# Attention, expert layer and gated MLP on one core: the load queue reordered, two pair sums on VectorE, two MLP weight steps loaded earlier

**Profiler page.** One profiled execution on the slowest core, in us unless ns is written; L12 is line 12 of the kernel. 1 busy time (PEld: TensorE's weight loads), 2 busy tenths in 40 slices (PEclk: granted clock), 3 DMA queues, 4 the chain that ended last, 5 costly groups with the idle time before them and its releaser, 6 DMA issues.

```text
span 639.1 us, 9852 instructions
## 1 busy us (share of the span) xinstructions
PE 587.5 (92%) x3052; PEld 498.8 (78%) x3053; DVE 297.7 (47%) x686; ACT 252.6 (40%) x554; POOL 70.9 (11%) x128
## 2 busy tenths in 40 slices
PE   5887999943799999999997999999999999999995
PEld 4687899942588888888885888888888888888884
DVE  7455666766724622552235444344334344444431
ACT  4554677632524422442133333334333344333321
POOL 5530220001110111011000000002000001100002
PEclk9988999975989999999997999999999999999998
DMA  9797122114751551024125333334433223423301
GB/s 254 166 252 211 48 54 67 50 36 165 259 191 45 172 173 50 33 74 154 35 76 174 85 96 97 99 98 151 114 98 97 91 79 98 163 89 93 98 17 66
DMA packets 97771, 71.41 MB, mean 112 GB/s; under 512 B 33744, under 2 KB 82896, under 8 KB 97744
## 3 DMA queue, kind: packets, MB, share of 16 engines
q1 hardware_dynamic: 94544, 60.52, 32.4%
q0 software_dynamic: 3200, 10.55, 4.7%
HBM read 61.30 MB, written 9.75 MB: 111 GB/s over the span
## 4 chain that ended last, share of the span: by engine, by line
PE 78%; SPq 8%; DMA 4%; DVE 4%; issue 2%; ACT 1%; DVEq 0%; POOL 0%; POOLq 0%; ACTq 0%
PE bank L1130 10%; PE bank L1132 10%; PE bank L1131 10%; PE bank L1141 5%; PE bank L1143 5%; PE bank L1142 5%; PE bank L1076 4%; PE bank L1078 4%; PE bank L1077 4%; PE bank L1057 3%; PE bank L1055 3%; PE bank L1056 3%; SPq L367 3%; PE bank L888 3%; PE bank L1064 2%
## 5 line engine op out<-in xcount | busy, mean ns | idle before, releaser
L1477 DVE TENSOR_TENSOR hid<-bank,sig 128x512 f32<-128x512 f32 x36 | 24.9, 692 | 138.5 <-PE bank L1132 138.5
L1141 PE MATMUL bank<-w_hi_o,hid_hi 128*128 128x512 f32 x144 | 57.1, 397 | 3.9 <-DVE hid_lo L1481 3.9
L1143 PE MATMUL bank<-w_hi_o,hid_lo 128*128 128x512 f32 x144 | 57.0, 396 | 0.0
L1142 PE MATMUL bank<-w_lo_o,hid_hi 128*128 128x512 f32 x144 | 57.0, 396 | 0.0
L1130 PE MATMUL bank<-x_hi,w_hi_g 128*128 128x512 f32 x144 | 56.5, 392 | 0.0
L652 ACT ACTIVATE probs<-probs,neg_max 128x184 f32<-128x184 f32 x96 | 42.2, 440 | 35.6 <-DVE neg_max L1243 35.6
L1132 PE MATMUL bank<-x_hi,w_lo_g 128*128 128x512 f32 x144 | 56.1, 389 | 0.0
L1131 PE MATMUL bank<-x_lo,w_hi_g 128*128 128x512 f32 x144 | 56.0, 389 | 0.0
L1130 PE MATMUL bank<-x_hi,w_hi_v 128*128 128x512 f32 x144 | 56.0, 389 | 0.0
L1131 PE MATMUL bank<-x_lo,w_hi_v 128*128 128x512 f32 x144 | 56.0, 389 | 0.0
L1132 PE MATMUL bank<-x_hi,w_lo_v 128*128 128x512 f32 x144 | 56.0, 389 | 0.0
(11 more groups left out here) (210 smaller groups left out, 1197.2 us busy)
## 6 DMA issues: line engine op xcount, KB each, us to landing
stage_g<-in_moe_w_gate_dram SPq DMA_DIRECT2D x36, 256.0 KB, 3.2
stage_v<-in_moe_w_val_dram SPq DMA_DIRECT2D x36, 256.0 KB, 3.6
stage_o<-in_moe_w_out_dram SPq DMA_DIRECT2D x36, 256.0 KB, 2.6
w_raw<-in_moe_w_dram SPq DMA_DIRECT2D x6, 1024.0 KB, 5.2
w_raw<-in_moe_w_dram SPq DMA_DIRECT2D x3, 2048.0 KB, 9.8
y_tokens<-y_cur POOLq DMA_DIRECT2D x13, 256.0 KB, 2.3
q_in<-in_q_dram SPq DMA_DIRECT2D x12, 256.0 KB, 3.1
k_raw<-in_k_dram SPq DMA_DIRECT2D x16, 192.0 KB, 3.9
```

The lines of the kernel that those rows point to most:

```text
L1141: pe.matmul(bank[2 + t][:, :], hid_hi[u][:, rows], w_hi[u][2][:, :], start=start, stop=False)
L1142: pe.matmul(bank[2 + t][:, :], hid_hi[u][:, rows], w_lo[u][2][:, :], start=False, stop=False)
L1143: last = pe.matmul(bank[2 + t][:, :], hid_lo[u][:, rows], w_hi[u][2][:, :], start=False, stop=stop)
```

**Old kernel.**

| what | value |
|---|---|
| time, median of 3 runs | 642.53 us (642.38 to 643.28) |
| profiled execution: its time, its span | 640.76 us, 639.1 us |
| granted TensorE clock, mean | 0.964 of full speed |
| PE busy | 587.5 us (92%) |
| DVE, ACT, POOL busy | 297.7 us (47%), 252.6 us (40%), 70.9 us (11%) |
| DMA moved | 71.41 MB, mean 112 GB/s |

**Reference program.**

```python
def _attn_ref(q, k, v):                       # block 32, window 16
    k_sum = k.reshape(B, H, nb, block, D).max(axis=3)
    v_sum = v.reshape(B, H, nb, block, D).mean(axis=3)
    scores_l = scale * np.matmul(q, k.transpose(0, 1, 3, 2))
    mask_l = np.abs(pos[:, None] - pos[None, :]) < window
    scores_s = scale * np.einsum('bhsd,bhnd->bhsn', q, k_sum) + np.log(block)
    scores_all = np.concatenate([np.where(mask_l, scores_l, -1e9), scores_s], axis=-1)
    a = np.exp(scores_all - np.max(scores_all, axis=-1, keepdims=True))
    a = a / (np.sum(a, axis=-1, keepdims=True) + 1e-09)
    return np.matmul(a, np.concatenate([v, v_sum], axis=2))

def _moe_ref(x, w_gate, w_output_gate, w1, w2):   # x 1536 x 512, 8 experts, F 1024
    logits = x @ w_gate
    e_idx = np.argmax(logits, axis=1)
    gate_w = softmax(logits)[np.arange(N), e_idx]
    eom = 1.0 / (1.0 + np.exp(-(x @ w_output_gate)))
    for e in range(E):
        mask = e_idx == e
        h = np.maximum(x[mask] @ w1[e], 0.0)
        out[mask] = gate_w[mask, None] * eom[mask, e, None] * (h @ w2[e])

def _moe2_ref(x, w_gate, w_val, w_out):           # 512 -> 1536 -> 512
    gate = 1.0 / (1.0 + np.exp(-(x @ w_gate)))
    return gate * (x @ w_val) @ w_out
```

**Modification.** The q tiles 2 and 3 are issued before and after the rest of V of batch 0, and every later q tile stands first in its turn of the loop over tiles, two tiles earlier than before. The loads of K, of the pairs and of V of batch 1 are spread over that loop (n = 0 to 3), K's half units are turned in tiles 2 to 4 instead of 1 to 3, and steps 0 and 1 of the MLP are loaded in turns 6 and 7. VectorE adds the pairs 0 and 1 of batch 0, GpSimd pair 2, each pair has a semaphore of its own, and TensorE sums them in two parts. ScalarE waits at its start for the zeroed q_t alone. Steps 2 and 3 of the MLP are loaded ahead of the wait for the last y.

```diff
-        K_UNITS = {1: {1: 0, 2: 1, 4: 2}, 2: {1: 3, 2: 4, 4: 5}, 3: {1: 6, 2: 7}}
+        K_UNITS = {2: {1: 0, 2: 1, 4: 2}, 3: {1: 3, 2: 4, 4: 5}, 4: {1: 6, 2: 7}}
...
+            def load_next_q(n):
+
+                sp.wait_ge(q_turned, n - 1)
+                load_q(n)
...
             load_v(0, range(4), v_first_loaded)
             load_q(1)
-            load_v_rest(0)
+            load_next_q(2)
+            load_v_rest(0, range(4))
+            load_v(TB - 1, (1, 3), v_loaded[0])
+            load_next_q(3)
             sp.dma_start(wgo[:, :, 0:E], w_gate.rearrange("(k p) e -> p k e", p=P)).then_inc(gates_loaded, 16)
             sp.dma_start(wgo[:, :, E:2 * E], w_out_gate.rearrange("(k p) e -> p k e", p=P)).then_inc(gates_loaded, 16)
-
-            sp.wait_ge(q_turned, 1)
-            load_q(2)
             sp.wait_ge(k_parted, HP)
-            for hp in range(HP):
+            for hp in range(HP // 2):
                 load_k(1, hp)
-            load_pairs(1)
-            sp.wait_ge(q_turned, 2)
-            load_q(3)
-            sp.wait_ge(v_zeroed, 6)
-            load_v(TB, range(4), v_loaded[1])
-            load_v_rest(1)
-            sp.wait_ge(q_turned, 3)
-            load_q(4)
...
-            load_step(None, 0, 0)
-            load_step(None, 1, 1)
             for n in range(NT):
-                if 4 < n + 2 < NT:
-
-                    sp.wait_ge(q_turned, n + 1)
-                    load_q(n + 2)
-
+                if n + 4 < NT:
+                    load_next_q(n + 4)
+                if n == 0:
+                    for hp in range(HP // 2, HP):
+                        load_k(1, hp)
+                if n == 1:
+                    load_pairs(1)
+
+                    sp.wait_ge(v_zeroed, 6)
+                    load_v(TB, range(4), v_loaded[1])
+                if n == 2:
+                    load_v_rest(1, (0, 1))
+                if n == 3:
+                    load_v_rest(1, (2, 3))
+                    load_v(2 * TB - 1, (1, 3), v_loaded[1])
+                if n in (6, 7):
+                    load_step(None, n - 6, n - 6)
                 sp.wait_ge(x_ready, n + 1)
                 sp.dma_start(x_dram[n * P:(n + 1) * P, 0:DM], x_tile[n % 2][:, :]).then_inc(x_stored[n % 2], 16)
...
             for tg in range(TG):
                 done = sp.value_load(table[0:1, T_DONE + tg:T_DONE + tg + 1], min_val=NT - 4 * (TG - 1 - tg), max_val=NBLK)
+                if tg == TG - 1:
+                    for m in (2, 3):
+                        sp.wait_ge(gv_lo, 2 * m - 2)
+                        load_step(m, m, m % 2)
                 sp.wait_ge(y_stored, 16 * done)
                 sp.sem_inc(waited, 1)
                 load_y(tg)
             for tg in range(TG):
-                with sp.Fori(1 if tg == 0 else 0, NF // 2) as j:
+                with sp.Fori(2 if tg == 0 else 0, NF // 2) as j:
...
-            add_pairs(0)
+            add_pairs(0, (2,))
...
-            act.wait_ge(pads_made, PADS)
+            act.wait_ge(q_zeroed, 2)
             qt_copy(0, 0)
...
-            for g in range(4):
+            for g in range(3):
                 exps(g, g, 0)
+            vsum_copy(0)
+            exps(3, 3, 0)
             qt_copy(1, 1)
-            vsum_copy(0)
...
-            for g in range(3):
-
+            for g in range(2):
                 pe.wait_ge(kall_ready, 3 * (g + 1))
-                if g == 2:
-
-                    pe.wait_ge(max_done, 1)
                 scores(0, g, 0)
+
+            pe.wait_ge(kt_copied, 2 * HP)
+            pe.wait_ge(mean_made, 1)
+            sum_v(0, (0, 1))
+            pe.wait_ge(kall_ready, 9)
+            pe.wait_ge(max_done, 1)
+            scores(0, 2, 0)
             turn_probs(0, 0)
             turn_probs(1, 1)
+            sum_v(0, (2,))
             pe.wait_ge(kall_ready, 3 * HP)
             scores(0, 3, 0)
-
             turn_q(1, 1, 16)
-
-            pe.wait_ge(kt_copied, 2 * HP)
-            pe.wait_ge(mean_made, 1)
-            sum_v(0)
...
-            for hp in range(3):
+            def add_pairs(i):
+                dve.wait_ge(pair_loaded[i], 16)
+                dve.tensor_tensor(v_pair[:, i, :, 0, :], v_pair[:, i, :, 0, :], v_pair[:, i, :, 1, :], ALU.add)\
+                    .then_inc(pair_added[i], 1)
+
+            part_k(0)
+            for b in range(B):
+                dve.memset(v_first[0:WINDOW, b * TB, :, :], 0.0).then_inc(v_zeroed, 1)
+                dve.memset(v_last[64:96, b * TB + TB - 1, :, :], 0.0).then_inc(v_zeroed, 1)
+            for hp in range(1, 3):
                 part_k(hp)
             sum_keys(0)
             part_k(3)
-            for m in range(1, HP):
+            for m in range(1, HP - 1):
                 sum_keys(m)
+            add_pairs(0)
+            sum_keys(HP - 1)
+            add_pairs(1)
```

More of the change, by code:

```diff
@@ L209, in attention_moe_gated_mlp @@
         pair_loaded = [sem(f"pair_loaded{i}") for i in range(TB // 2)]
-        pair_added = sem("pair_added")
+        pair_added = [sem(f"pair_added{i}") for i in range(TB // 2)]
+        q_zeroed = sem("q_zeroed")
         q_loaded = [sem(f"q_loaded{i}") for i in range(2)]
@@ L308, in x2_bank @@
             return bank[(6, 7, 0, 1)[kk] if tg == 0 else 6 + kk % 2]
-        PADS = 11
+        PADS = 9
         V_REST = 4 * HP + 2
-        K_UNITS = {1: {1: 0, 2: 1, 4: 2}, 2: {1: 3, 2: 4, 4: 5}, 3: {1: 6, 2: 7}}
+        K_UNITS = {2: {1: 0, 2: 1, 4: 2}, 3: {1: 3, 2: 4, 4: 5}, 4: {1: 6, 2: 7}}
         def kt_bank(m, half):
@@ L319, in kt_bank @@
                 return bank[4 + 2 * (m % 2) + half]
-            return bank[7] if 2 * (m - HP) + half in (K_UNITS[1][4], K_UNITS[2][4]) else bank[3]
+            return bank[7] if 2 * (m - HP) + half in (K_UNITS[2][4], K_UNITS[3][4]) else bank[3]
         block = ctx.enter_context(nc.Block())
@@ L357, in load_v, with load_v_rest @@
                         sp.dma_start(dst[row0 + lo:row0 + hi, :, :], v_eo[b, eo, lo:hi, :, :]).then_inc(signal, 16)
-            def load_v_rest(b):
+            def load_v_rest(b, parts):
                 n0 = b * TB
[L361 to L368, removed]
+                for i, (dst, eo, row, tiles) in enumerate(((v_first[:, n0 + 1:n0 + TB, :, :], 0, P - WINDOW, TB - 1),
+                                                           (v_mid[0:SE, n0 + 1:n0 + TB - 1, :, 0:D], 0, 2 * P - WINDOW, TB - 2),
+                                                           (v_mid[KE:P, n0 + 1:n0 + TB, :, D:2 * D], 1, P - WINDOW, TB - 1),
+                                                           (v_last[0:SO, n0 + 1:n0 + TB - 1, :, :], 1, P + KM - WINDOW, TB - 2))):
+                    if i in parts:
+                        for a in range(HP):
+                            src = v_eo[b, eo, row:row + tiles * P, a, :].rearrange("(t p) d -> p t d", p=P)
+                            sp.dma_start(dst[:, :, a, :], src[0:dst.shape[0], :, :]).then_inc(v_loaded[b], 16)
+            def load_next_q(n):
+                sp.wait_ge(q_turned, n - 1)
+                load_q(n)
             load_q(0)
@@ L484, in _ @@
             for i in range(2):
-                pool.memset(q_t[i][:, :, :], 0.0).then_inc(pads_made, 1)
+                pool.memset(q_t[i][:, :, :], 0.0).then_inc(q_zeroed, 1)
                 pool.memset(k_all[:, :, i * TB, 0:WINDOW], 0.0).then_inc(pads_made, 1)
@@ L533, in part_k, with add_pairs @@
                     .then_inc(k_parted, 1)
-            def add_pairs(b):
-                for i in range(TB // 2):
+            def add_pairs(b, parts):
+                for i in parts:
                     pool.wait_ge(pair_loaded[i], 16 * (b + 1))
-                    pool.tensor_tensor(v_pair[:, i, :, 0, :], v_pair[:, i, :, 0, :], v_pair[:, i, :, 1, :], ALU.add).then_inc(pair_added, 1)
+                    pool.tensor_tensor(v_pair[:, i, :, 0, :], v_pair[:, i, :, 0, :], v_pair[:, i, :, 1, :], ALU.add)\
+                        .then_inc(pair_added[i], 1)
             def lay_out(m):
@@ L589, in _ @@
                 lay_out(m)
-            add_pairs(1)
+            add_pairs(1, range(TB // 2))
             spread(1)
@@ L698, in _ @@
             tile(0, 0, first=True)
-            tile(1, 1, units=K_UNITS[1])
+            tile(1, 1)
             tile(2, 0, units=K_UNITS[2])
             tile(3, 1, units=K_UNITS[3])
-            tile(4, 0)
+            tile(4, 0, units=K_UNITS[4])
             vsum_copy(1)
@@ L876, in turn_q, with sum_v @@
                 last.then_inc(q_turned, 1)
-            def sum_v(b):
-                for i in range(TB // 2):
-                    pe.wait_ge(pair_added, b * (TB // 2) + i + 1)
+            def sum_v(b, parts):
+                for i in parts:
+                    pe.wait_ge(pair_added[i], b + 1)
                     last = pe.matmul(bank[7][:, :], mean_w[:, 16 - 8 * i:16 - 8 * i + P],
                                      v_pair[:, i, :, 0, :], start=(i == 0), stop=(i == TB // 2 - 1))
-                last.then_inc(vsum_made, 1)
```

(28 more changed lines are left out.)

**After the run.** The edit saved 2.5% of the run time.

The changed kernel takes 626.83 us (median of four runs, 625.36 to 629.11) against 642.9 us before (four runs, 642.38 to 645.02): a ratio of 0.9754, with a 95% interval of 0.9731 to 0.9776. The profiled execution took 625.36 us with a span of 623.7 us, 15.4 us less than before, at a mean granted clock of 0.973 against 0.964.

A forecast was written before the change was run, and what follows sets the result against it. TensorE and SyncE's load queue bound the kernel until about 75 us, then TensorE alone. Attention's 8.8 us and the MLP's 6.5 us give 15.3 us, so 642.5 becomes 627.3 us, range 622.5 to 633.

The forecast's parts named there:

- attention part: Attention, ahead of the MLP: a gain of 6.3 + 1.5 + 2 + 1 - 2 = 8.8 us.
- x_tile wait: In attention: TensorE's 1.5 us wait for x_tile, whose store stood behind SyncE's queue, goes away.
- earlier V sums: In attention: moving two pair sums off GpSimd lets the V sums finish earlier, gaining 1 us.
- low clock: In attention: two 4 us windows at clock 0.80 and 0.75 after the waits, counted as a 2 us gain.
- new waits: In attention: later gate weights and batch 1 pair sums behind the last K units cost about 2 us.
- MLP part: First to_out of the MLP: early loading removes a 3.9 us wait and 2.6 us of clock loss, 6.5 us.
- q waits: In attention: 6.3 us of TensorE waits for q tiles queued behind V, and K and V of batch 1, go away.
- The other side: Tiles 2 to 5: late batch 1 K and V, three 3 us stalls, near 644 us; chance of slower 0.02.

**Why the prediction was right, and where its steps missed.**

The time was forecast at 627.3 us and measured at 626.83. The forecast was a gain of 15.3 us (taken off 642.5 us this is 627.2); the profiled span fell by 15.4 us, and the medians by 16.1. Not every step was right. In the attention part two gains did not come (the x_tile wait and the earlier V sums), while the low clock gave more and the new waits cost less than forecast; that these errors nearly cancelled was luck.

**The main cause, in two parts.** The first MLP output step waited 3.9 us for the split of weights that were loaded only after the last wait for y, and it then ran at the low clock. Loading them earlier took both away: with these loads late again and all else as in the changed kernel the time was 634.72 us against 626.83, by the ratios to the kernel before 7.1 us. The rest is in attention, and nearly all of it was given by one thing: in SyncE's program neither the q tiles nor the stores of x stand behind loads that are needed later. The kernel before with q tiles and two x stores moved, and nothing else, took 633.41 us, 8.7 us less than its 642.1 (9.4 by the ratio, 0.9853). By the ratios the two parts are 7.1 and 9.4 us, each known to about 2 us, and the whole change is 15.8 us: they add up to it within that, and leave nothing that could be told from zero for the pair sums and for the spreading of K and V.

By the turn of the last x tile the attention part is 8.4 us in the trace of the changed kernel (132.93 to 124.51 us). The same code up to that point, in the kernel with the late MLP loads, reached this turn at 126.22 us, a gain of 6.7 us. Of the difference 1.6 us are a low clock behind the wait for x_tile near 60 us, which came in the one execution and not in the other, so the 8.4 us against a forecast of 8.8 is in part the luck of that execution.

**MLP part, right.** The prediction had 3.9 us for the wait of the first output step and 2.6 us for the low clock behind it. Between the first gate product and the first output step the traces show 14.95 us before and 10.88 after, 4.1 us, and from there to the end 297.0 and 294.4 us, 2.6 us.

**q waits, right in size, incomplete in cause.** The prediction said that 6.3 us of q waits lie in the place of q in the queue and go away. They went. But it took the q order for the cause of the gain, and moving q alone made the kernel 3.7 us slower (646.13 against 642.44 us). TensorE then stood 12.5 us for x_tile of the third tile. With two x buffers that tile could not be written before the first store had landed, and SyncE reached this store only at 57.8 us, 2.0 us later than in the kernel before. With the two stores moved and the q tiles left where they were the time did not change either (ratio 1.0009, 0.9988 to 1.0030), but there q tile 4 was issued 1.6 us later, behind a store, and the q waits grew from 6.3 to 9.0 us, so the stores by themselves were not measured. Two limits of one queue stood close to each other: the q waits had slowed TensorE until the late store hardly showed. The change in question moved both, since its loop over tiles issues each store between groups of loads. The prediction put the store down as 1.5 us, which is what was seen of it, and not the 12.5 us that stood behind the q waits.

**x_tile wait, wrong.** The prediction had this 1.5 us wait go with the late store. It stayed, as 1.9 us one tile later. In the kernel before, the timeline of VectorE had a second reason beside the store:

```profile
58.87 0.95 DVE L1211 TENSOR_REDUCE k_sum<-k_all 128x24 f32<-128x768 f32 x1 [1.59 <-ACT k_all L619]
59.74 0.16 DVE L1255 TENSOR_SCALAR row_eps<-row_sum 128x8 f32<-128x8 f32 x1
59.94 0.20 DVE L1257 RECIPROCAL row_inv<-row_eps 128x8 f32<-128x8 f32 x1
60.27 0.69 DVE L1263 TENSOR_TENSOR x_tile<-bank,row_inv 128x512 f32<-128x512 f32 x1
```

The reciprocal ended at 60.14 us and x_tile began at 60.27, so without the store it could have come about 0.1 us earlier. The maximum of K keys (k_sum), which needs ScalarE's copy of the half unit of K turned behind the fourth pair of heads, held it as well. In the changed kernel it is the only holder: x_tile of the fourth tile starts at 60.65 us, right behind a reciprocal that ends at 60.61. With no half unit behind the fourth pair the wait vanished from the trace, and the time stayed (625.66 us), since three waits for q_t of up to 0.5 us came in its place.

**Pair sums, wrong.** The prediction gave 1 us for the earlier sums of V. The first outputs do start 1.75 us earlier (22.35 to 20.60 us), but the next scores start at 23.27 us instead of 23.38. VectorE's two sums of 0.68 us each stand ahead of its first minimum, which starts at 15.73 us instead of 14.71, and ScalarE copies q_t last, so TensorE waits 1.5 us for it. With the pair sums back on GpSimd the kernel took 628.28 us, and the turn of the first x tile came 0.3 us later, no later than in another trace that has the sums on VectorE (32.84 and 32.85 us). By the traces the step is worth nothing that stands out of their scatter; the times alone do not exclude 1.5 us.

**New waits, half of the forecast.** The prediction charged 2 us for gate weights that come later and for pair sums of batch 1 that stand behind the last K units. The gate weights cost 1.0 us, issued until 28.4 us instead of 26.4. The pair sums of batch 1 caused no wait. Their six matmuls on TensorE took 3.00 us instead of 2.79, but the same code took 2.79 us in the kernel with the late MLP loads, so these 0.2 us belong to this one trace.

**Low clock in attention, too small.** The prediction counted 2 us, from the mean clock of two windows of 4 us. The low clock reached past both: 0.55 from 42 to 44 us and 0.64 from 56 to 58 us. Tile 1 fell from 13.01 to 8.07 us between turns of x: 2.28 us of that are the q wait, 1.0 us the three half units of K that moved to later tiles (0.33 us each), and the remaining 1.6 us low clock. Tile 2 fell by 5.14 us, of which 2.39 are q, 1.51 x_tile and 1.2 clock. That makes about 2.9 us of low clock, as what is left of the two differences. With the smaller new waits it made up for most of the two steps that failed. In this trace the terms are q 6.3, low clock 2.9, x_tile -0.4, pair sums 0.1 and new waits -1.2, 7.7 us together of the measured 8.4. Of the other 0.7 us, 0.5 are a wait for q_t at 69.31 us in the kernel before, which the changed kernel does not have and the prediction did not name.

**The other side.** The prediction named late K and V of batch 1 as the way to end slower, with VectorE's two sums adding 2.5 us ahead of the first softmax. No such wait shows in the changed kernel, and the first minimum came 1.0 us later. The slow case that exists, q early and the stores late (646.13 us), was not named.

In SyncE's queue a store waits for its tile, and what is written behind it waits too: in the kernel before, the fourth x tile was written until 69.91 us, its store was issued at 69.94 and the q tile written behind it at 70.30, 3.4 us after TensorE had finished with the q tile before. This agrees with the page "DMA: Bandwidth & Descriptors" of the Trainium skill, which says in its section "Anatomy of one DMA", for DMAs issued by GpSimd, that a semaphore wait is made by the issuing sequencer before the dispatch, and that the DMA engines wait for none.

The issues themselves also add up. Eight v_mid loads of 80 KB took 4.59 us to issue, about 0.6 us each with 2.6 us to land, and SyncE was issuing loads until 55.7 us. The same page of the Trainium skill, in "Issuing engines are not separate DMA queues", calls the sequencer's time to start a DMA "usually small relative to the DMA itself"; here one issue was about a fifth of its DMA. Which of the two held the queue up, the issuing or the DMA engines, is not shown: from 42 to 44 us, while these eight were being issued, the DMA share was 1.07, at 240 GB/s.

**What to carry to other kernels.**

In a queue that one engine fills in program order, list for each entry when it is needed, stores included: a store frees a buffer, and its deadline is that of the next writer of this buffer. Before moving one late transfer up, look for the next limit that its wait hides: a small wait just behind a large one can be the visible end of a wait many times its size. A load behind a wait that it does not need should be moved ahead of it. Count for this not only the wait but also the low clock behind it, here 3.9 and 2.6 us.

**What the runs showed of the hardware that was not expected.**

**The same wait can end with a low clock or not.** The changed kernel and the same kernel with MLP steps 2 and 3 loaded late again are the same program up to the MLP. In both, TensorE waits 1.9 us for x_tile near 60 us. The windows of the changed kernel behind it:

```profile
62.00:64.00 2.00, 2.00 (x19) 2.00 (x17) 1.47 (x9) 1.63 (x6) 0.00 (x0) 1.00 0.74 168
64.00:66.00 2.00, 2.00 (x19) 2.00 (x18) 0.55 (x3) 1.48 (x6) 0.45 (x2) 1.00 0.62 193
```

and those of the kernel with late MLP loads:

```profile
62.00:64.00 2.00, 2.00 (x12) 2.00 (x11) 0.98 (x6) 1.31 (x6) 0.00 (x0) 0.59 0.70 157
64.00:66.00 2.00, 2.00 (x11) 2.00 (x11) 0.86 (x5) 0.96 (x4) 0.00 (x0) 0.55 0.67 185
```

From this turn of x to the next turn of q it took 5.20 us in the one (61.48 to 66.68) and 6.78 us in the other (61.80 to 68.58): 1.6 us in the same code. The kernel with the pair sums back on GpSimd had the wait and the low clock too (0.52 and 0.62 in the same two windows). This may be one source of the 625.36 to 629.11 us over which the runs of the changed kernel spread; only the fastest of them has a trace. A mean clock of 0.59 in such a window is a mix of the two levels, mostly 1.2 GHz, with some 2.4 GHz. In the kernel before, the matmuls of the first output step start 0.43 us apart at a clock of 0.50 (342 to 346 us), and those of the gate product 0.23 us apart at 1.00. The page "TensorE: Matmul & The Clock Gate" of the Trainium skill has these two levels in its part on the clock gate, and in "Wait — 56ns, not 53.3ns?" gives 426.7 ns and 215.7 ns from start to start for 512 columns. The first agrees; for the second this trace has 227 ns, which decides here.

**The same issues can take longer.** With the q tiles alone moved up, the same eight v_mid loads of batch 1 took 5.90 us to issue instead of 4.59, and the first x store came at 57.80 us instead of 55.77. Why these issues took longer was not tried.
